# Second MoE of attention, soft MoE, top-1 MoE: token 0's expert first, and a first unit of tokens 0 to 255 in their own order

**Profiler page.** The page is one execution under the profiler, slowest core; times in us unless marked ns, Lnnn a source line. Parts: engine busy times, 40 slices in busy tenths (PEclk is TensorE's granted clock), DMA queues, the critical chain, the costliest instruction groups (busy, mean ns, idle before and its releaser), DMA issues. The chain is left out here.

```text
span 432.3 us, 9517 instructions
## 1 busy us (share of the span) xinstructions
PE 412.6 (95%) x3096; PEld 344.4 (80%) x3097; DVE 235.9 (55%) x793; ACT 209.1 (48%) x412; POOL 208.0 (48%) x213
## 2 busy tenths in 40 slices
PE   8999999999999999989969989999999999999993
PEld 7899999999999998543315957688888888888883
DVE  6667777776777776566001759574333233333332
ACT  3887778878888874422010016273333333223332
POOL 4999999999999920020001020144433444333331
PEclk9999999999999999999998998999999999999998
DMA  7866989899977379589995379411111111111220
GB/s 226 295 225 246 402 345 397 341 380 323 364 273 247 91 248 379 217 303 360 389 387 180 99 292 335 164 61 38 61 61 61 61 61 36 58 54 57 53 44 28
DMA packets 29111, 89.09 MB, mean 206 GB/s; under 512 B 3408, under 2 KB 5968, under 8 KB 29072
## 3 DMA queue, kind: packets, MB, share of 16 engines
q1 hardware_dynamic: 25456, 78.47, 49.2%
q0 software_dynamic: 3296, 9.70, 7.1%
q10 hardware_dynamic: 320, 0.42, 0.4%
HBM read 80.72 MB, written 8.13 MB: 205 GB/s over the span
## 5 line engine op out<-in xcount | busy, mean ns | idle before, releaser
L543 ACT ACTIVATE shared<-shared,nm 128x256 f32<-128x256 f32 (+1 forms) x192 | 83.7, 484 | 30.0 <-DVE nm L656 29.9
L466 PE MATMUL O<-V,PTs 128*128 128x65 f32 x704 | 90.1, 269 | 0.0
L656 DVE CUSTOM_DVE_ANT_0 shared<-S,TA 128x256 f32<-128x256 f32 (+1 forms) x192 | 68.7, 396 | 34.4 <-PE S L439 32.3
L466 PEld LDWEIGHTS O<-V,PTs 128*128 128x128 f32 x704 | 86.5, 191 | 1.2 <-issue 1.0
L1668 PE MATMUL Yq<-w2h,hh 128*128 x200 | 80.4, 402 | 0.4 <-issue 0.4
L1669 PE MATMUL Yq<-w2l,hh 128*128 x200 | 78.8, 394 | 0.0
L1670 PE MATMUL Yq<-w2h,hl 128*128 x200 | 78.8, 394 | 0.0
L401 POOL TENSOR_TENSOR kl<-k_raw,kh 128x816 fp32r<-128x816 f32 x30 | 57.9, 1930 | 3.9 <-ACT kh L558 1.9
L1981 DVE SCALAR_TENSOR_TENSOR hl<-Gp,hh 128x512 fp32r<-128x512 f32 x56 | 37.8, 687 | 36.5 <-ACT hh L1781 36.5
L397 POOL TENSOR_TENSOR qs<-q_raw,qs 64x768 fp32r<-64x768 f32 x30 | 54.8, 1825 | 2.4
L448 PE MATMUL PT<-ident,shared 128*128 128x128 f32 x352 | 54.8, 274 | 0.0
(11 more groups left out here) (256 smaller groups left out, 555.9 us busy)
## 6 DMA issues: line engine op xcount, KB each, us to landing
mem<-in_moe_w SPq DMA_DIRECT2D x9, 2048.0 KB, 11.7
ext<-in_moe_w SPq DMA_DIRECT2D x6, 2048.0 KB, 15.4
V<-in_v SPq DMA_DIRECT2D x16, 715.0 KB, 6.7
k_raw<-in_k SPq DMA_DIRECT2D x13, 816.0 KB, 7.0
q_raw<-in_q SPq DMA_DIRECT2D x13, 768.0 KB, 4.5
xmem<-in_moe_w SPq DMA_DIRECT2D x2, 2048.0 KB, 7.9
w2h<-in_moe_w SPq DMA_DIRECT2D x1, 2048.0 KB, 10.0
w2l<-in_moe_w SPq DMA_DIRECT2D x1, 2048.0 KB, 15.9
```

The source lines that it names most:

```text
L466: mm = pe.matmul(O[grp % 2][:, at:at + VC], PTs[:, par, (h * kbs + kb) * P:(h * kbs + kb + 1) * P], V[buf][:, h, vb, :], start=(n == 0), s ...
L543: nc.scalar.activation(Pb[:, par, h, 0:width(g)], Pb[:, par, h, 0:width(g)], ACT.Exp, bias=nm[:, par, h:h + 1], scale=-1.0).then_inc(exp_d ...
L656: v.tensor_tensor_reduce(Pb[:, par, h, 0:w], S[par][h][:, 0:w], tab, -SCALE, HUGE, ALU.add, ALU.min, nm[:, par, h:h + 1]).then_inc(biased, 1)
```

**Starting point.**

| what | value |
|---|---|
| time, median of 3 runs | 433.49 us (432.04 to 435.69) |
| the profiled execution's own time | 434.04 us |
| its span | 432.3 us |
| PE busy | 412.6 us, 95% |
| VectorE (DVE) busy | 235.9 us, 55% |
| ScalarE (ACT) busy | 209.1 us, 48% |
| GpSimd (POOL) busy | 208.0 us, 48% |
| data moved | 89.09 MB, mean 206 GB/s |
| granted TensorE clock, mean | 0.988 |

**Computes.**

```python
x = attention(q, k, v)            # 4 x 8 heads, 768 tokens, 64 per head -> x[3072, 512]
# soft MoE: 32 slots, 8 experts
logits = x @ phi
slot_out = experts(softmax(logits, axis=0).T @ x)         # [32, 512]
c = softmax(logits, axis=1)                               # [3072, 32]
x = c @ slot_out
# top-1 MoE: 8 experts, w1[e] 512x1024, w2[e] 1024x512
logits = x @ w_gate
expert_idx = argmax(logits, axis=1)
gate_w = softmax(logits)[arange(N), expert_idx]
for e in range(8):
    mask = expert_idx == e
    if not mask.any(): continue
    out[mask] = gate_w[mask, None] * (relu(x[mask] @ w1[e]) @ w2[e])
```

**Patch.** The expert of token 0 is found ahead of the rest of the routing, from a gate product for the first tile group alone, and its weights are loaded from then on, w1 in two halves and w2 in three parts. Experts are ordered cyclically from it. The first unit is tokens 0 to 255 in their own order; its rows of c are turned from an array in on-chip memory, with no sort and no gather. Tokens among them that belong to other experts are computed there too, but their rows aren't stored, and they are sorted into their own expert's tiles with all the others. Two tiles' worth of places is added ahead of the first expert's count. All tokens from there on are sorted once, in front of unit 0's hidden products. Some mask building and one subtraction of the w2 split move to GpSimd; one copy moves from GpSimd to ScalarE.

```diff
     def _(sp):
+        sp.wait_ge(lead_found, 2)
+        e0 = sp.value_load(first_e[0:1, 0:1], min_val=0, max_val=NE - 1)
+        load_first_v1(sp, e0, 0)
+        load_first_v1(sp, e0, 1)
+        load_rows(sp, e0, slice(0, FC // 2), v2_half)
+        load_rows(sp, e0, slice(FC // 2, 3 * FC // 4), v2_third)
+        load_rows(sp, e0, slice(3 * FC // 4, FC), v2_loaded[0])
         sp.wait_ge(experts_known, 1)
-        for r in range(2):
-            e = number(sp, r)
-            if r:
-                sp.wait_ge(gathered, 32)
-                load_rows(sp, e0, slice(FC // 2, 3 * FC // 4), v2_third)
-                load_rows(sp, e0, slice(3 * FC // 4, FC), v2_loaded[0])
-            else:
-                e0 = e
-            load_v1(sp, e, r)
-            if r:
-                load_v2(sp, e, w2l[:, r, :].bitcast(F32), v2_loaded[r])
-            else:
-                load_rows(sp, e, slice(0, FC // 2), v2_half)
+        e = number(sp, 1)
+        load_v1(sp, e)
+        load_v2(sp, e, w2l[:, 1, :].bitcast(F32), v2_loaded[1])
         used = count(sp)
...
-        gather(0, 0)
-        pool.wait_ge(v2_half, 16)
-        nc.gpsimd.tensor_copy(w2h[:, 0, chunk(0)], w2l[:, 0, chunk(0)].bitcast(F32)).then_inc(w2_first, 1)
+        pool.wait_ge(c_stored, 16)
+        pool.wait_ge(cg_turned, 1)
+        pool.wait_ge(hot_done, 2)
+        for t in range(0, TT, TT // 3):
+            own = slice(t, t + TT // 3)
+            nc.gpsimd.tensor_tensor(OW[:, own, 0, :], OA[:, own],
+                                    tok[:, own].unsqueeze(2).to_broadcast([P, TT // 3, MAXT]), ALU.mult
+                                    ).then_inc(tokens_hot, 1)
+        pool.wait_ge(w2_high, 2)
+        w = w2l[:, 0, chunk(1)]
+        nc.gpsimd.tensor_tensor(w, w.bitcast(F32), w2h[:, 0, chunk(1)].bitcast(F32), ALU.subtract
+                                ).then_inc(rest_second, 1)
         pool.wait_ge(src_ready, 1)
-        gather(1, 1)
+        gather(1)
         pool.wait_ge(rt_ready, 1)
...
         pe.wait_ge(ct_out, 2)
+        pe.matmul(L0p, CT[:, 0, :], GWs[:, 0, :], start=True, stop=True).then_inc(l2_done, 1)
         for g in range(TT // REP):
             mm = pe.matmul(L2p[:, g * REP * NE:(g + 1) * REP * NE], CT[:, g, :],
                            GWs[:].rearrange("p r e -> p (r e)"), start=True, stop=True)
         mm.then_inc(l2_done, 1)
+        pe.wait_ge(lead_found, 1)
+        pe.matmul(Ep, ones[0:1, :], m0[0:1, 1:2], start=True, stop=True).then_inc(lead_spread, 1)
+        pe.wait_ge(c4_done, 1)
+        for i in range(2):
+            mm = pe.transpose(C0p[:, i * P:(i + 1) * P], C4[:, i].rearrange("p r s -> p (r s)"), ident[:])
+        mm.then_inc(cg_turned, 1)
         busy(9)
         pe.wait_ge(oh_done, 1)
         pe.wait_ge(lt_done, 1)
-        pe.matmul(Rp, lt[:], cnt[:], start=True, stop=True)
-        pe.matmul(Tp, ones[:], cnt[:], start=True, stop=True).then_inc(ranks_done, 1)
-        busy(26)
-        pe.wait_ge(first_hot, 1)
-        for t in range(TT):
-            if t % REP == 0:
-                pe.wait_ge(hot_done, t // REP + 1)
-            mm = pe.matmul(Sp[:, FIRST], OB[:, t, :], FW[:, 2 * t:2 * t + P], start=(t == 0), stop=(t == TT - 1))
-            if t % REP == REP - 1 and t + 1 < TT:
-                busy(1)
-        mm.then_inc(first_sorted, 1)
+        pe.matmul(Rp, lt[:], cnt[:], start=True, stop=False)
+        pe.matmul(Rp, ones[:], ahead[:], start=False, stop=True)
+        pe.matmul(Tp, ones[:], cnt[:], start=True, stop=False)
+        pe.matmul(Tp, ones[:], ahead[:], start=False, stop=True).then_inc(ranks_done, 1)
+        busy(28)
         def fold_parts(r):
             later = not isinstance(r, int) or r > 0
             if later:
-                pe.wait_ge(v1_loaded[1], r * 16)
-            else:
-                pe.wait_ge(v1_loaded[0], 16)
+                pe.wait_ge(v1_loaded, r * 16)
             for half in range(2):
+                if not later:
+                    pe.wait_ge(v1_half[half], 16)
                 for c in range(DC):
...
                 pe.wait_ge(g_low, r * 2)
+            else:
+                pe.wait_ge(cgt_out, 1)
             for half in range(2):
...
         fold_sums(0)
-        sort(slice(0, 1), slice(0, MAXT), range(0, TT // 3))
-        busy(2)
-        turn(0)
+        sort(slice(0, 1), slice(0, MAXT))
         hidden(0)
-        sort(slice(0, 1), slice(0, MAXT), range(TT // 3, TT))
         pe.wait_ge(experts_known, 1)
...
         nc.scalar.activation(E2[:], T2[:], ACT.Exp).then_inc(r_exp, 1)
+        act.wait_ge(cg_turned, 1)
+        nc.scalar.copy(CgT[:], C0p).then_inc(cgt_out, 1)
         act.wait_ge(experts_known, 1)
...
-        act.wait_ge(w2_first, 1)
-        act.sem_inc(w2_high, 1)
-        turned_out(0)
+        high_in_place(0, 0)
         high_in_place(0, 1)
-        for q in range(4):
-            relu(0, q)
+        relu(0, 0)
+        relu(0, 1)
         high_in_place(0, 2)
+        relu(0, 2)
+        relu(0, 3)
         high_in_place(0, 3)
...
         v.tensor_copy(col[:], col_i[:])
+        v.memset(oh[:, 0, 0:2], 0.0)
+        v.memset(ahead[:, 1:NE], 0.0)
+        v.memset(ahead[:, 0:1], 2.0)
         step(v.tensor_copy(tok[:], tok_i[:]))
-        v.tensor_scalar(FW[:, 2 * TT:], col[:, 0:P - 2], 0.0, None, ALU.mult)
         dve.wait_ge(l2_done, 1)
+        step(v.tensor_reduce(m0[:, 0:1], L0p[0:1], AX, ALU.max))
+        step(v.scalar_tensor_tensor(t0[:], L0p[0:1], m0[:, 0:1], ex[0:1, :], ALU.is_equal, ALU.mult))
+        v.tensor_reduce(m0[:, 1:2], t0[:], AX, ALU.min).then_inc(lead_found, 1)
+        dve.wait_ge(lead_found, 1)
+        v.tensor_scalar(first_e[:], m0[:, 1:2], float(NE), None, ALU.add).then_inc(lead_found, 1)
+        dve.wait_ge(l2_done, 2)
         L2 = L2p.rearrange("p (t e) -> p t e", e=NE)
         step(v.tensor_reduce(m2[:], L2, AX, ALU.max))
         v.tensor_tensor(T2[:], L2, over_experts(m2[:]), ALU.subtract).then_inc(r_shifted, 1)
+        dve.wait_ge(lead_spread, 1)
+        v.tensor_copy(lead_e[:], Ep)
         dve.wait_ge(r_shifted, 1)
         step(v.scalar_tensor_tensor(T1[:], T2[:], 0.0, over_tiles(ex[:]), ALU.is_equal, ALU.mult))
         step(v.tensor_reduce(m2[:], T1[:], AX, ALU.min))
-        step(v.tensor_tensor(by_tile(oh[:]), over_experts(m2[:]), over_tiles(ex[:]), ALU.is_equal))
+        step(v.tensor_scalar(wrap[:], m2[:], lead_e[:, 0:1], float(NE), ALU.is_lt, ALU.mult))
+        step(v.scalar_tensor_tensor(m2[:], m2[:], lead_e[:, 0:1], wrap[:], ALU.subtract, ALU.add))
+        v.tensor_tensor(by_tile(oh[:])[:, 0:2, 1:NE], m2[:, 0:2].unsqueeze(2).to_broadcast([P, 2, NE - 1]),
+                        col[:, 1:NE].unsqueeze(1).to_broadcast([P, 2, NE - 1]), ALU.is_equal)
+        step(v.tensor_tensor(by_tile(oh[:])[:, 2:TT], m2[:, 2:TT].unsqueeze(2).to_broadcast([P, TT - 2, NE]),
+                             col[:, 0:NE].unsqueeze(1).to_broadcast([P, TT - 2, NE]), ALU.is_equal))
         v.tensor_reduce(cnt[:], oh[:], AX, ALU.add).then_inc(oh_done, 1)
         v.tensor_tensor_scan(flat(cum[:]), flat(keep[:]), flat(oh[:]), 0.0, ALU.mult, ALU.add)
+        step(v.tensor_scalar(owner[:, 0, :], col[0:1, 0:NE], m0[:, 1:2], None, ALU.add))
+        step(v.tensor_scalar(owner[:, 1, :], owner[:, 0, :], 0.0, float(NE), ALU.is_lt, ALU.mult))
+        v.tensor_tensor(owner[:, 2, :], owner[:, 0, :], owner[:, 1, :], ALU.add)
         dve.wait_ge(ranks_done, 1)
...
         v.scalar_tensor_tensor(pairs[:], nt[:, 0, :], 2.0, lead[:], ALU.mult, ALU.mult)
-        step(v.tensor_tensor(pick[:, 0], sel[:], col[0:1, 0:NE].unsqueeze(1).to_broadcast([1, NE, NE]), ALU.mult))
+        step(v.tensor_tensor(pick[:, 0], sel[:], owner[:, 2, :].unsqueeze(1).to_broadcast([1, NE, NE]), ALU.mult))
         v.tensor_tensor(spans[:], pairs[:], nt[:, 1, :], ALU.max)
...
         step(v.tensor_scalar(ab_i[:, 1, :], pos_i[:], P - 1, None, ALU.bitwise_and))
-        step(v.tensor_copy(ab[:], ab_i[:]))
-        step(v.tensor_tensor(F1[:], ab[:, 0, :].unsqueeze(2).to_broadcast([P, TT, 2]),
-                             col[:, 0:2].unsqueeze(1).to_broadcast([P, TT, 2]), ALU.is_equal))
-        v.tensor_tensor(FW[:, 0:2 * TT].rearrange("p (t b) -> p t b", b=2), F1[:],
-                        tok[:].unsqueeze(2).to_broadcast([P, TT, 2]), ALU.mult).then_inc(first_hot, 1)
+        v.tensor_copy(ab[:], ab_i[:]).then_inc(hot_done, 1)
+        dve.wait_ge(hot_done, 1)
+        v.tensor_tensor(OA, ab[:, 0, :].unsqueeze(2).to_broadcast([P, TT, MAXT]),
+                        col[:, 0:MAXT].unsqueeze(1).to_broadcast([P, TT, MAXT]), ALU.is_equal).then_inc(hot_done, 1)
+        dve.wait_ge(cg_turned, 1)
         dve.wait_ge(c_stored, 16)
         for t in range(0, TT, REP):
             v.tensor_tensor(OB[:, t:t + REP, :], ab[:, 1, t:t + REP].unsqueeze(2).to_broadcast([P, REP, P]),
                             col[:].unsqueeze(1).to_broadcast([P, REP, P]), ALU.is_equal).then_inc(hot_done, 1)
-        dve.wait_ge(first_sorted, 1)
```

(103 more changed lines are left out.)

**Outcome.** Run time went up by 13.7%.

The changed kernel takes 494.02 us (median of 4 runs, 492.94 to 494.82) against 434.41 us before: a ratio of 1.137, 95% interval 1.1319 to 1.1421. It is 59.6 us slower, where 5.1 us faster had been forecast.

A forecast was written before the change was run, and what follows sets the result against it. TensorE was taken to bind from the second MoE's first tile on, with 200 products in 25 tiles, so only that tile's start counted. Starting 5.1 us earlier gave 433.5 - 5.1 = 428.4 us, range 424.8 to 432.5 us.

The forecast's parts named there:

- the assumption that token 0 belongs to the large expert: Second MoE, leading expert: the forecast of 428.4 us keeps 25 tiles, with token 0 belonging to the large one.
- all ways to slower together: Whole kernel: every case that ends slower by over 1%, chance 0.10.
- the strongest way to slower: Second MoE: token 0 belongs to the small expert, 24 tiles run one by one with a wait each; 475 us.
- The head start: Second MoE: the first tile starts 5.1 us earlier, and this is kept to the end.
- the fold: Ahead of the first tile: folding starts near 251.4 us, 4.1 us earlier, and takes 5.18 us to its last subtraction.
- the first tile: Second MoE on TensorE: starts near 259.6 us in place of 264.69 us, 5.1 us earlier.
- The weights were no longer waited for: First expert's w1: load issued at about 241 us, both halves there by 250, so the wait goes.
- The filler after the ranks: TensorE: 6.05 us from 243.51 before; about 1 us of routing steps and two more products end it near 251.4.
- The mask building on VectorE: Beside the fold: takes its old 3.69 us, starts some 2 us later, ends near 254.7 us, just in time.
- The last subtraction: End of the fold: 5.18 us after folding starts, so at 256.6 us.
- The 16 sort products behind the hidden products: First tile: these are gone, counted towards its start near 259.6 us, 5.1 us earlier.
- The count of tiles when the large expert leads: Second MoE: stays 25, 24 of one expert and 1 of another; places lost are no more than the other's tokens.

**Why the prediction was wrong.**

**The step that failed is the assumption that token 0 belongs to the large expert.** The forecast of 428.4 us was built on it, and all ways to slower together had a chance of 0.10. Here the reference's routing gives 3062 tokens to expert 0 and 10 to expert 3, and token 0 is one of the 10:

```
tokens per expert: 3062 0 0 10 0 0 0 0
the ten of expert 3: 0 1 219 768 769 770 771 773 779 1027
```

No row of the trace before told this; the reference, run on these inputs, does. It isn't mere chance either: eight of the ten are within the first twelve positions of a sequence of 768 tokens. Under the attention's mask such a token sees few keys and is unlike the rest, so a small share of odd tokens is no measure of the chance that the very first one is odd. That this is why they go to expert 3 is argued from the reference, not shown by a run.

**The main cause of the measured outcome is that order of the experts.** Only the leading expert's tiles go in pairs. With token 0's small expert in the lead, the large one's 24 tiles each run alone. This was shown both ways: with the changed kernel's lead looked up from token 1536, of the large expert, the time fell from 494.0 to 429.3 us; with nothing but the order rotated in the kernel before, it rose from 434.5 to 492.3 us, and with the first unit's 256 places counted ahead of the small expert as well, to 498.4 us. (The rotated order alone also had a pause of 4.16 us for the large expert's w2, which the changed kernel hides behind its second pair.)

**The size of the loss was known in kind and put too low in amount.** The prediction named this case as the strongest way to slower and gave 475 us, 46.6 us over its own 428.4; it is 494. The traces have its terms. From the second group of hidden products to the last, the kernel before took 140.98 us (283.44 to 424.42) and the changed one 202.30 us (278.88 to 481.18), 61.3 us more. 23 periods of a single tile, at 7.93 us against 6.06 us for half a pair, are 43 us: in each, TensorE stands idle for 0.99 us until VectorE has split the first quarter of the hidden values, and the tile has a whole group of eight hidden products (0.95 us) instead of half a group; these make 1.5 of the 1.87 us. The rest was not taken apart, but each tile also has two products of its own that turn its gathered rows, and a pair shares them. Three more tiles at 6.06 us are 18.2 us: the places of the first unit are counted ahead of the small expert, whose seven tokens outside the first unit then open a second pair, so it gets four tiles' worth of products (28 tiles instead of 25). The prediction's words for this case name only the large expert's 24 tiles, so the three more tiles are the term it leaves out. The head start of 4.6 us goes off. The remaining 2.0 us lie behind the last group of hidden products (9.9 us against 7.9 us), where the last rows are scattered: in the kernel before these are the small expert's ten rows, 0.02 MB, and in the changed one a tile of the large expert, 0.24 MB. The sum, 43.0 + 18.2 - 4.6 + 2.0 = 58.6 us, is near the 58.8 us between the two traces' spans.

**What the early load and the first unit bring was forecast well in its sum, and less well in its steps.** The prediction had the fold at 251.4 us and the first tile at 259.6 us, 5.1 us earlier than before; they came at 252.4 and 260.9 us, 3.8 us earlier. The weights were no longer waited for, and TensorE's filler (products whose results nobody reads) set the start of the fold, as said. Three steps were off:

- The filler after the ranks was to start about 1 us later than before, for the added routing steps, and started 2.45 us later (245.96 to 243.51 us); 0.4 us of it stood already ahead of the second MoE. The filler ahead of the ranks took 3.53 us for the same 18 products that took 2.25 us before, and the ranks' first product, at 245.15 us, came right behind it, 0.9 us after the counts were ready. (The terms that the prediction names for 251.4 us also add up to some 251.0 us only.)
- The mask building on VectorE was taken at its old 3.69 us and took 5.12 us, with GpSimd at work beside it. It was to end just in time, and ended at 257.06 us; the fold's first subtraction began at 257.08 us, while its operand had been ready at 255.99 us. The last subtraction was done at 258.38 us, where 256.6 us had been forecast.
- The 16 sort products behind the hidden products were counted as a gain for being gone. In the kernel before they filled TensorE's time, 1.85 us, while the activation and the split were made. Without them the first product with w2 stood 1.06 us for VectorE, the same pause that each single tile has.

```profile
240.22 2.25 PE L1571 MATMUL Cp<-ones,ident 128*128 128x128 f32 x18
...
262.46 1.85 PE L1579 MATMUL Sp<-work 128*128 128x36 f32 x16
```

and in the changed kernel

```profile
241.78 3.53 PE L1582 MATMUL Cp<-ones,ident 128*128 128x128 f32 x18
245.15 0.29 PE L1639 MATMUL Yq<-cnt,lt 128*128 128x8 f32 x2
```

By the second unit's hidden products the head start is 4.6 us. The 0.8 us more were not forecast and are in part luck: in the kernel before, some eight products of the first tile ran at the lower clock (below), and the way from the first tile to the second unit's hidden products took 18.75 us. It took 17.97 us in the changed kernel, and 17.8 us with the kernel before's own load and sorts, a rotated order and 256 more places, where the clock stayed at 1.00. With the large expert in the lead the head start is kept to the end: 429.3 us, where 428.4 us had been forecast for that case. What the early load, the ungathered first unit and the single sort each bring of these 5 us was not tried apart.

**The count of tiles when the large expert leads was right, and its reason incomplete.** The prediction read from the 25 tiles that they can only be 24 of one expert and 1 of another. By the count alone they could also be 22 and 3; it is the 14 groups of hidden products (112 products) that fix 12 pairs and one single tile. That the places lost in the first unit add no tile in this case held: 200 products.

**The chances.** The case in which token 0 belongs to the small expert costs 60 us and stood within the 0.10 for slower. It was to be weighed by the tokens' positions, and not by the small expert's share of the tokens, which is 10 in 3072.

**What to carry to other kernels.**

When a kernel's fast path is given to whatever comes first, ask which input decides that, and whether the largest group still gets it; here a choice by one token was worth 65 us against a head start of 5 us. A look at the count of products in the page (200 or 224) tells such a change of shape apart from a change of speed before any wait is read. And a small group run first must last long enough to cover the next group's loads and splits.

**What the runs showed of the hardware.**

- With the order alone rotated, TensorE stood 4.16 us without products, and its granted clock was 0.68 and 0.64 in the two windows of 5 us from 290 us on. Products of 512 columns started 0.42 to 0.43 us apart at first, at the lower of its two levels (1.2 GHz), and 0.23 us apart again from 298.5 us on, at the upper one (2.4 GHz). The changed kernel's pauses of 0.99 us in every single tile left the clock at 1.00 from 300 to 480 us. The Trainium skill (TensorE: Matmul & The Clock Gate, "Wait — 56ns, not 53.3ns?") has 426.7 ns at 1.2 GHz and 215.7 ns at 2.4 GHz for 512 columns; the trace agrees on the first, and is some 12 ns above the second in the steady tiles (0.2275 us).
- The clock also fell where TensorE had no long pause. In the kernel before it was 0.66 between 265 and 270 us, with the products of the first tile 0.43 us apart from 265.42 us on, and the longest idle time in the 9 us ahead of it was 0.46 us. In the changed kernel it was 0.83 between 240 and 250 us, where TensorE was busy throughout.

```profile
265.00:270.00 5.00, 5.00 (x16) 0.66 1.00 389
```

```profile
240.00:250.00 10.00, 10.00 (x76) 0.83 0.85 290
```

- The Trainium skill (Perfetto Trace Analysis, "Optimization Strategies") advises to work on the engines that block TensorE when it stands idle. By that rule the 24.2 us on VectorE would be the thing to mend in the changed kernel; the runs show that they are a part of the 60 us and a result of the order: with the large expert in the lead they are 1.1 us.
- GpSimd took 3.07 us for the subtraction of 128x1024 that takes VectorE 1.22 us. While GpSimd multiplied masks for 3.09 us, VectorE's six mask instructions took 5.12 us instead of 3.69. That the two engines slowed each other was not tried alone.
